# Linear attention and two FFN layers in fp32r: four units ahead of the first FFN block

### What does this kernel compute?

```python
# attention: B=4, H=8, S=768, D=48, a state per head that decays by alpha
for t in range(S):
    state = alpha[:, :, t, :, None] * state + np.einsum('bhd,bhe->bhde', k[:, :, t], v[:, :, t])
    y[:, :, t] = np.einsum('bhd,bhde->bhe', q[:, :, t], state)
x = y.transpose(0, 2, 1, 3).reshape(3072, 384)
h = x @ w_in                                    # 384 -> 2048
x = (np.maximum(h, 0) + a * np.minimum(h, 0)) @ w_out     # 2048 -> 384
h = x @ w_in2                                   # the second layer
g = np.where(h >= 1, h, np.where(h <= -1, 0, (h + 1) ** 2 / 4))
out = g @ w_out2
```

### Which lines change?

The first layer gets six blocks of four units in place of 2, 2, 4, 4, 4, 4, 4. Units 0 to 3 are finished before the FFN, in buffers that units 0 and 1 used; VectorE works their parts in a new order. The two pairs of the next block are laid over the 16 steps of block 0 at places of their own. Warm-up matmuls go from 24 to 14 and filling matmuls are placed anew. Loads are reordered. The last output tile is copied and stored in two halves, the second from ScalarE's queue.

```diff
-FIRST = (2, 2, 4, 4, 4, 4, 4)
+FIRST = (4, 4, 4, 4, 4, 4)
...
+BEGUN = FIRST[0]
-PIECES = ((("prod", 13), ("inv", 12), ("scale", 11)), (("prod", 10), ("inv", 9), ("scale", 8)))
-FIRST_PIECES = ((("prod", 12), ("inv", 11), ("scale", 10)), (("prod", 9), ("inv", 8), ("scale", 7)))
-FIRST_LAGS = (("scores", 5), ("keys", 4), ("mix", 2), ("turn", 0))
-for _p in range(1, UNITS // 2):
-    _turn = 12 + 8 * (_p - 1)
+PIECES = ((("prod", 12), ("inv", 11), ("scale", 10)), (("prod", 9), ("inv", 8), ("scale", 7)))
+FIRST_STEPS = {
+    2: ((("scores", 5), ("keys", 6), ("mix", 7), ("turn", 8)),
+        ((("prod", 0), ("inv", 0), ("scale", 1)), (("prod", 1), ("inv", 2), ("scale", 3)))),
+    3: ((("scores", 10), ("keys", 11), ("mix", 12), ("turn", 13)),
+        ((("prod", 4), ("inv", 5), ("scale", 6)), (("prod", 6), ("inv", 7), ("scale", 8)))),
+}
+for _p in range(BEGUN // 2, UNITS // 2):
+    _turn = 4 + 8 * (_p - 2)
...
-ORDER = ("turn", "scores", "keys", "prod", "inv", "scale", "mix")
+ORDER = ("turn", "scores", "keys", "scale", "prod", "inv", "mix")
 FIRST_PLAN = [("keys", 0), ("scores", 0), ("sums", 0), ("keys", 1), ("scores", 1), ("outputs", 0), ("outputs", 1),
-              ("turn", 0), ("turn", 1), ("sums", 1)]
-WARM = 24
-FILL = {("sums", 0): 4, ("sums", 1): 1}
+              ("sums", 1), ("turn", 0), ("turn", 1), ("keys", 2), ("scores", 2), ("outputs", 2), ("sums", 2), ("turn", 2),
+              ("keys", 3), ("scores", 3), ("outputs", 3), ("turn", 3), ("sums", 3)]
+WARM = 14
+FILL = {("sums", 0): 4, ("turn", 1): 6, ("turn", 2): 5, ("sums", 3): 1}
...
@@ scalar
+                if n == BLOCKS - 1 and m == KT - 1:
+                    c, h = SIZES[n] // 2, width(n) // 2
+                    nc.scalar.activation(y_of(n, m)[:, 0:c], y_ps[m][:, 0:h].rearrange("p (c t) -> p c t", t=CHUNK),
+                                         ACT.Copy).then_inc(y_copied[m], 1)
+                    nc.scalar.activation(y_of(n, m)[:, c:], y_ps[m][:, h:].rearrange("p (c t) -> p c t", t=CHUNK),
+                                         ACT.Copy).then_inc(last_copied, 1)
+                    act.wait_ge(last_copied, 1)
+                    t = CHUNK * STARTS[n] + h
+                    act.dma_start(out[m][:, t:t + h].rearrange("p (c t) -> p c t", t=CHUNK), y_of(n, m)[:, c:]).then_inc(stored, 16)
+                    return
...
             split_w(0)
             split_w(1)
             copy_k(1)
-            split_w(2)
-            split_w(3)
             copy_outputs(0)
             copy_outputs(1)
             turn_hi(0)
             turn_hi(1)
+            split_w(2)
+            copy_k(2)
+            split_w(3)
+            copy_outputs(2)
+            turn_hi(2)
+            copy_k(3)
+            copy_outputs(3)
+            turn_hi(3)
             split_w(4)
...
@@ vector
-            for u in range(2):
+            def decay(u):
                 running_product(u)
                 inverse(u)
                 scale_k_q(u)
+
+            def masks(u):
+                for e in range(2):
+                    mask(u, e)
+
+            decay(0)
+            decay(1)
             dve.wait_ge(causal_set, 2)
             dve.wait_ge(state_cleared, 1)
-            for u in range(2):
-                for e in range(2):
-                    mask(u, e)
+            masks(0)
             dve.wait_ge(slopes_loaded, 16)
             nc.vector.tensor_scalar(slopes[:], slopes[:], -1.0, 1.0, ALU.mult, ALU.add).then_inc(slopes_set, 1)
+            masks(1)
             update_state(0)
+            decay(2)
             turn_lo(0)
             turn_lo(1)
             update_state(1)
+            masks(2)
+            decay(3)
+            turn_lo(2)
+            masks(3)
+            update_state(2)
+            turn_lo(3)
+            update_state(3)
...
```

More of the change, by code:

```diff
@@ L41 @@
 SCAN = PAIRS * SEG
+BEGUN = FIRST[0]
 PLAN = {}
 SCORED_AT = {}
-PIECES = ((("prod", 13), ("inv", 12), ("scale", 11)), (("prod", 10), ("inv", 9), ("scale", 8)))
-FIRST_PIECES = ((("prod", 12), ("inv", 11), ("scale", 10)), (("prod", 9), ("inv", 8), ("scale", 7)))
 LAGS = (("scores", 6), ("keys", 4), ("mix", 2), ("turn", 0))
-FIRST_LAGS = (("scores", 5), ("keys", 4), ("mix", 2), ("turn", 0))
-for _p in range(1, UNITS // 2):
-    _turn = 12 + 8 * (_p - 1)
-    _lags, _pieces = (FIRST_LAGS, FIRST_PIECES) if _p == 1 else (LAGS, PIECES)
-    SCORED_AT[_turn - _lags[0][1]] = _p
+PIECES = ((("prod", 12), ("inv", 11), ("scale", 10)), (("prod", 9), ("inv", 8), ("scale", 7)))
[7 more added lines that the diff above has]
+    _turn = 4 + 8 * (_p - 2)
+    _stages, _pieces = FIRST_STEPS.get(_p) or (tuple((x, _turn - lag) for x, lag in LAGS),
+                                               tuple(tuple((x, _turn - lag) for x, lag in one) for one in PIECES))
+    SCORED_AT[_stages[0][1]] = _p
     for _i in range(2):
-        for _stage, _lag in _lags + _pieces[_i]:
-            PLAN.setdefault(_turn - _lag, []).append((_stage, 2 * _p + _i))
-ORDER = ("turn", "scores", "keys", "prod", "inv", "scale", "mix")
+        for _stage, _step in _stages + _pieces[_i]:
+            PLAN.setdefault(_step, []).append((_stage, 2 * _p + _i))
+ORDER = ("turn", "scores", "keys", "scale", "prod", "inv", "mix")
 FIRST_PLAN = [("keys", 0), ("scores", 0), ("sums", 0), ("keys", 1), ("scores", 1), ("outputs", 0), ("outputs", 1),
-              ("turn", 0), ("turn", 1), ("sums", 1)]
-WARM = 24
-FILL = {("sums", 0): 4, ("sums", 1): 1}
+              ("sums", 1), ("turn", 0), ("turn", 1), ("keys", 2), ("scores", 2), ("outputs", 2), ("sums", 2), ("turn", 2),
+              ("keys", 3), ("scores", 3), ("outputs", 3), ("turn", 3), ("sums", 3)]
+WARM = 14
+FILL = {("sums", 0): 4, ("turn", 1): 6, ("turn", 2): 5, ("sums", 3): 1}
 def plan_of(step):
@@ L181, in build_program @@
         y_done = [sem(f"y_done{m}") for m in range(KT - 1)]
+        last_copied = sem("last_copied")
         y_copied = [sem(f"y_copied{m}") for m in range(KT)]
@@ L238, in scores_bank @@
         def scores_bank(u, e, s):
-            if u < 2:
-                return (a_ps, y_ps)[u][e]
+            if u < BEGUN:
+                return (a_ps, y_ps)[u % 2][e]
             return a_ps[e] if u % 2 == 0 else (t_ps, h_ps[s % 2])[e]
         def outputs_bank(u):
-            return (a_ps, y_ps)[u][0] if u < 2 else a_ps[u % 2]
+            if u == BEGUN - 1:
+                return y_ps[2]
+            return (a_ps, y_ps)[u % 2][0] if u < BEGUN else a_ps[u % 2]
         def sums_of_pair(u):
             half = PAIRS * HD
-            bank, at = ((h_ps, y_ps)[u][1], 0) if u < 2 else (t_ps, half * (u % 2))
+            bank, at = ((h_ps, y_ps)[u % 2][1], 0) if u < BEGUN else (t_ps, half * (u % 2))
             return bank[:, at:at + half].rearrange("p (h d) -> p h d", h=PAIRS)
         def scored(u, e):
-            return 2 * u + e + 1 if u < 2 else 4 * (u // 2) + (2, 0)[u % 2] + e + 1
+            return 2 * u + e + 1 if u < BEGUN else 4 * (u // 2) + (2, 0)[u % 2] + e + 1
         def masked_at(u, e):
-            return 2 * u + e + 1 if u < 2 else 4 * (u // 2) + ((3, 4), (2, 1))[u % 2][e]
+            return 2 * u + e + 1 if u < BEGUN else 4 * (u // 2) + ((3, 4), (2, 1))[u % 2][e]
         def pair_masked(u):
-            return 2 * u + 2 if u < 2 else 4 * (u // 2) + 4
+            return 2 * u + 2 if u < BEGUN else 4 * (u // 2) + 4
         def h_bank(s):
@@ L270, in turn_bank, with turn_of_last @@
         def turn_bank(u):
-            return (t_ps, y_ps[2])[u] if u < 2 else a_ps[u % 2]
-        def turn_of_second(m):
-            return ((y_ps[2], a_ps[0], a_ps[1])[m])[:, 0:P]
+            return (t_ps, y_ps[2])[u % 2] if u < BEGUN else a_ps[u % 2]
+        def turn_of_last(m):
+            return ((y_ps[0], a_ps[0], a_ps[1])[m])[:, 0:P]
         def att_of(u):
@@ L324, in _ @@
             load_v(1)
[L325 to L329, removed]
             load_alpha(2)
             load_qk(2)
-            for i in range(7, 9):
-                load_weights(i)
+            load_weights(0)
+            load_weights(1)
+            sp.dma_start(slopes[:], alpha).then_inc(slopes_loaded, 16)
             load_alpha(3)
             load_qk(3)
-            for i in range(9, RAW_FIRST):
-                load_weights(i)
+            load_weights(2)
             load_v(2)
             load_v(3)
+            for i in range(3, 5):
+                load_weights(i)
+            load_alpha(4)
+            load_qk(4)
+            load_alpha(5)
+            load_qk(5)
+            for i in range(5, RAW_FIRST):
+                load_weights(i)
+            load_v(4)
+            load_v(5)
             for i in range(RAW_FIRST, FT):
                 load_weights(i)
-            for u in range(4, UNITS, 2):
+            for u in range(BEGUN + 2, UNITS, 2):
                 for load in (load_alpha, load_qk, load_v):
@@ L351, in _ @@
                     sp.wait_ge(y_copied[m], n + 1)
-                    sp.dma_start(out[m][:, t:t + width(n)].rearrange("p (c t) -> p c t", t=CHUNK),
```

(50 more changed lines are left out.)

### What does the profiler show before the change?

One profiled execution on the slowest core, in us unless ns is written; L12 is line 12 of the kernel. 1 busy time (PEld: TensorE's weight loads), 2 busy tenths in 40 slices (PEclk: granted clock), 3 DMA queues, 4 the chain that ended last, 5 costly groups with the idle time before them and its releaser, 6 DMA issues.

```text
span 898.2 us, 14308 instructions
## 1 busy us (share of the span) xinstructions
PE 889.9 (99%) x5746; PEld 754.1 (84%) x5746; DVE 443.3 (49%) x617; ACT 299.4 (33%) x563; POOL 298.6 (33%) x267
## 2 busy tenths in 40 slices
PE   9999999999999999999999999999999999999998
PEld 8899988888888888888888888888888888888886
DVE  6997865656566565641255633333333333333332
ACT  4544332233223222322344432232332232322222
POOL 4433222323223222322243343343343343343332
PEclk9999999999999999999999999999999999999999
DMA  9622112012020202002023000100100100100101
GB/s 301 201 81 76 46 41 80 29 52 68 13 80 1 80 1 80 19 1 71 1 89 104 20 1 1 36 1 0 36 1 1 36 0 1 36 1 0 36 1 35
DMA packets 32002, 39.46 MB, mean 44 GB/s; under 512 B 2112, under 2 KB 25152, under 8 KB 31936
## 3 DMA queue, kind: packets, MB, share of 16 engines
q1 hardware_dynamic: 31696, 38.44, 14.1%
q10 hardware_dynamic: 240, 0.11, 0.0%
HBM read 33.82 MB, written 4.72 MB: 43 GB/s over the span
## 4 chain that ended last, share of the span: by engine, by line
PE 94%; DVE 1%; issue 1%; ACT 0%; DVEq 0%
PE y_ps L835 14%; PE y_ps L836 14%; PE y_ps L837 14%; PE h_ps L835 10%; PE h_ps L837 10%; PE h_ps L836 10%; PE a_ps L835 3%; PE a_ps L836 3%; PE a_ps L837 3%; PE a_ps L778 2%; PE a_ps L770 2%; PE t_ps L835 1%; PE t_ps L836 1%; PE t_ps L837 1%; PE t_ps L753 1%; PE a_ps L753 1%
## 5 line engine op out<-in xcount | busy, mean ns | idle before, releaser
L392 POOL TENSOR_TENSOR g_lo<-g,g_hi 128x512 fp32r<-128x512 f32 (+1 forms) x208 | 254.8, 1225 | 582.1 <-ACT g_hi L484 581.2
L835 PE MATMUL y_ps<-g_lo,w_hi 128*128 128x512 f32 (+1 forms) x624 | 233.1, 374 | 0.6 <-POOL g_lo L392 0.5
L836 PE MATMUL y_ps<-g_hi,w_hi 128*128 128x512 f32 (+1 forms) x624 | 232.5, 373 | 0.0
L837 PE MATMUL y_ps<-g_hi,w_lo 128*128 128x512 f32 (+1 forms) x624 | 232.5, 373 | 0.0
L477 ACT ACTIVATE g<-h_ps 128x512 f32<-128x512 f32 (+1 forms) x151 | 83.5, 553 | 352.8 <-PE h_ps L837 348.7
L651 DVE SCALAR_TENSOR_TENSOR g<-g 128x512 f32<-128x512 f32 x96 | 66.5, 692 | 227.6 <-ACT g L477 227.6
L835 PE MATMUL h_ps<-x_lo,w_hi 128*128 128x512 f32 (+1 forms) x453 | 170.3, 376 | 1.6 <-DVE att L593 0.8
L837 PE MATMUL h_ps<-x_hi,w_lo 128*128 128x512 f32 (+1 forms) x453 | 166.3, 367 | 0.0
L836 PE MATMUL h_ps<-x_hi,w_hi 128*128 128x512 f32 (+1 forms) x453 | 166.1, 367 | 0.0
L644 DVE SCALAR_TENSOR_TENSOR g<-g,slopes,h_ps 128x512 f32<-128x512 f32 (+1 forms) x112 | 74.7, 668 | 133.2 <-ACT g L477 132.4
L835 PEld LDWEIGHTS y_ps<-g_lo,w_hi 128*128 128x128 f32 x624 | 117.4, 188 | 22.3 <-issue 1.5
(11 more groups left out here) (104 smaller groups left out, 804.9 us busy)
## 6 DMA issues: line engine op xcount, KB each, us to landing
qk_sb<-qk SPq DMA_DIRECT2D x24, 448.0 KB, 5.0
y_all<-w SPq DMA_DIRECT2D x16, 384.0 KB, 10.8
alpha_sb<-decays SPq DMA_DIRECT2D x23, 224.0 KB, 3.5
v_sb<-v SPq DMA_DIRECT2D x24, 192.0 KB, 2.9
y<-y_all SPq DMA_DIRECT2D x18, 256.0 KB, 2.8
qk_sb<-w SPq DMA_DIRECT2D x8, 384.0 KB, 3.0
alpha_sb<-w SPq DMA_DIRECT2D x4, 384.0 KB, 3.8
att<-w SPq DMA_DIRECT2D x4, 384.0 KB, 2.9
```

Of the source, the lines that this page charges most:

```text
L392: nc.gpsimd.tensor_tensor(g_lo[:, s % G_RING, 0:w_], g32[:, s % G32_RING, 0:w_], g_hi[:, s % G_RING, 0:w_].bitcast(F32), ALU.subtract).the ...
L835: nc.tensor.matmul(out_, wh, lo, start=start, stop=False)
L836: nc.tensor.matmul(out_, wh, hi, start=False, stop=False)
L837: last = nc.tensor.matmul(out_, wl, hi, start=False, stop=stop)
```

### How fast was the old version?

| | us |
|---|---|
| median of 3 runs (lowest to highest) | 898.91 (898.76 to 899.74) |
| the profiled execution / its span | 899.91 / 898.2 |
| TensorE (PE) busy | 889.9 (99%) |
| VectorE (DVE) busy | 443.3 (49%) |
| ScalarE (ACT) busy | 299.4 (33%) |
| GpSimd (POOL) busy | 298.6 (33%) |
| PE idle, waiting for anything, sum of the listed waits | 4.0 |

### What was predicted before the run?

TensorE was taken to bound the kernel, so time is the FFN's start plus TensorE work behind it: 898.9 - 16.0 + 13.5 - 0.2 = 896.2 us. Predicted 896.3 us, range 893.6 to 899.6.

### Did it help?

Slower: a run takes 0.61% more time than it did.

The changed kernel takes 905.15 us (median of 4, 903.92 to 905.57) against 899.33 us (median of 4) before: a ratio of 1.0061, 95% interval 1.0049 to 1.0073. It is 5.8 us slower. Taken again later beside other runs of the kernel before, it took 903.39 against 899.57 us, ratio 1.0044 (1.0030 to 1.0057). The profiled executions, from which the rows come, are 903.92 us (span 902.2) and 899.91 us (span 898.2): 4.0 us apart.

What follows compares the result with a forecast made beforehand.

Steps and rivals of the forecast that it cites:

- wide steps leave VectorE room: In block 0 of the FFN: only 1.5 us of the stalls stay, so 4.5 us are saved.
- the later start: In the prologue, ordered by VectorE: first FFN matmul at about 32 us, 13.5 us later.
- The saving behind the start: From the first FFN matmul on: wider matmuls, two units less and fewer stalls together save 16 us.
- the wider matmuls: In the FFN: 288 matmuls of 512 columns replace 576 of 256, 65.2 us for 69.1 us, 3.9 us saved.
- the two units that leave: Attention of units 2 and 3 moves before the FFN; at 3.8 us of TensorE each, 7.6 us saved behind the start.
- stalls of the narrow blocks: In the narrow blocks, where VectorE is full: TensorE stalls estimated at 6 us, of which 4.5 us are saved.
- The split last store: At the end of the kernel: storing the last output in two halves gives perhaps 0.2 us.
- The other side: Idle TensorE, fallen clock or missed handover in the prologue, FFN at 35 us, block 0 stalls kept: 902 us; slower 0.17.

### Why was the prediction wrong?

The forecast was 896.3 us (893.6 to 899.6), faster; measured were 905.15 us, slower than before. The kernel is bound by TensorE, and its time is the start of the FFN plus what TensorE does behind it. That frame held: in the profiled executions the start moved by +16.7 us, the part behind it by -12.7 us, the tail by nothing, and these add up to the +4.0 us of the last matmul. The forecast had +13.5, -16.0 and -0.2 us. So of the 7.7 us between its sum of 896.2 us and the profiled 903.9 us, 3.3 us lie behind the start, 3.2 us in the start and 0.2 us in the tail; the last 1.0 us is that the profiled execution before took 899.9 us and the sum began from a median of 898.9 us.

- **The step that failed most: that wide steps leave VectorE room, so that only 1.5 us of stalls stay.** The attention work laid over block 0 was taken to fit between its wide steps. On average it does, but VectorE works its list in order, and the change put a scan that is not urgent ahead of masks that are. TensorE waited 2.0 us for them and then ran at the lower clock. With that one scan moved one step later, alone, the kernel took 900.31 us instead of 905.15 us (903.39 us when measured again), and the part behind the start shrank from 862.9 to 859.4 us. This is the main cause of the measured outcome: 3.5 us of the 4.0 us by which the changed kernel was slower in the profiled executions. It does not bring the forecast gain; that was lost in the later start. With the wait filled by idle matmuls, so that only the clock was mended, the part behind the start fell by 1.6 us; the fallen clock is nearly half of the loss, the wait itself the rest.
- **The saving behind the start: right, once that wait is gone.** It was put at 16 us, 3.9 for the wider matmuls, 7.6 for the two units that leave, 4.5 for stalls of the narrow blocks. With the scan moved it is 875.6 - 859.4 = 16.2 us. Only the sum was tested; how it divides into the three was not. The traces say this much of the third: the gaps between neighbouring FFN matmuls beyond their usual pace add up to about 4 us from 18 to 84 us in the kernel before, where the forecast had put 6 us, and to about 1 us from 35 to 100 us with the scan moved (estimates from the start times, as some records can be missing).
- **The later start: mis-sized by 3.2 us.** It was forecast at 32 us, 13.5 us later, and came at 35.06 us, 16.7 us later. The sum had added VectorE's work as if it never waited; VectorE stood four times, 4.0 us together. It stood 1.37 us for the slopes (the activation's 8 KB of parameters; 1.04 to 3.08 us in other executions), whose load had moved behind the loads of unit 2 and was issued at 8.7 us instead of 5.0 us; with the instruction on them put at the end of the prologue the start was 1.4 us earlier. TensorE, idle for 2.3 us during unit 2's decays, ran unit 2's outputs at half clock; with the idle stretch filled the start was 1.1 us earlier in the trace, though the whole time (903.04 us) was not clear of the changed kernel's own runs (903.10 to 905.57 us). With both, and the scan moved, it came at 33.3 us, and VectorE still waited 2.3 us for scores. The advice that follows for such a sum: where two engines hand work to each other twice for each unit, add the handovers.
- **The split last store, put at 0.2 us, gave nothing**: 4.25 us from the last matmul to the end before, 4.26 after. The two half copies on ScalarE ended 1.09 us after the start of the last matmul, the whole copy before after 1.03 us.
- **The other side was named, and priced too low.** An idle TensorE, a fallen clock, a start at 35 us and a crowded block 0 were said to end at 902 us, with a chance of 0.17 for slower. All four came. Its own terms add up to more than was said: a start at 35 us (16.6 us later), a saving of 11.5 us, without the 4.5 us of stalls, and 0.2 us for the store give 903.8 us, and the profiled execution took 903.9 us. That the two agree so well is in part luck, as the stalls that came were not those of the narrow blocks but one wait of 2.0 us and the fallen clock behind it, and the forecast had put a fallen clock only into the prologue.

With the scan, the slopes and the idle stretch all repaired the kernel takes 898.58 us, ratio 0.9995 (0.9986 to 1.0005) to the kernel before. So, repaired this far, the geometry of six equal blocks is worth nothing or next to nothing: 16 us saved behind the start are paid for with 15 us of later start, because two more units are worked with nothing beside them to keep TensorE busy. This is not its limit: the filling in that kernel held TensorE and VectorE longer than the gap needed (VectorE's wait for unit 2's scores grew from 0.73 to 1.48 us), and a shorter one was not tried.

The medians differ by 5.8 us in the first group of runs, 3.8 us in the second. The traces explain 4.0 us; the executions of the changed kernel had mean granted clocks between 0.994 and 0.996, those of the repaired one between 0.998 and 1.00. That the clock falls further and the slopes land later in some executions fits the rest of the spread, but this is not shown: the unprofiled ones have no trace.

### What carries over to other kernels?

On an engine that works in order, look for what stands ahead of the instruction the bottleneck waits for next, not at its mean load: with VectorE 98% busy, one scan placed a step too early cost 3.5 us. When work is moved in front of the main loop, charge it with everything that only hides inside the loop, and count a wait of TensorE with the slow matmuls behind it. If such a wait can't be removed, matmuls that change nothing in it win back the clock's part.

### What did the runs show of the hardware?

Inside the FFN the granted clock fell behind a single idle stretch of 2.0 us: after 61.8 to 63.8 us without a matmul it went from 1.00 to 0.51 and stayed down past 67.5 us, although TensorE worked again from 63.8 us on. It fell in the same place in all four traces that kept the wait unfilled, and in none of the three that removed or filled it. In the prologue it fell behind shorter ones too. With the slopes put late, TensorE's longest wait before its clock fell at 22 to 24 us was 1.1 us:

```profile
19.98 0.57 PE L785 MATMUL t_ps<-ident,qk_sb 112*128 112x112 f32 x4 [1.09 <-DVE x_lo L670]
...
22.00:24.00 2.00, 1.53 (x21) 1.56 (x23) 2.00 (x3) 0.00 (x0) 0.00 (x0) 0.58 1.01 268
```

With all three repairs waits of 1.2 and 0.8 us passed with the clock at 1.00. The Trainium skill, "TensorE: Matmul & The Clock Gate", section "HAM oscillation — how this bites in real kernels", describes a kernel whose TensorE waits 3 to 5 us for data in every pass and begins each pass at the lower clock. The fall behind a wait agrees, with 0.42 us between wide matmuls against 0.226 us; but the waits ahead of a fall are shorter here, 2.0 us in the FFN and no more than 1.1 us in that prologue, and for this kernel the measured ones count.

VectorE's instructions with both inputs in SBUF stretch when they meet a subtraction of GpSimd: the scan of unit 6 took 2.33 us beside a subtraction of 1.29 us, and 1.22 us when it was moved to where GpSimd was idle; a scaling took 0.69 us alone and 1.80 us beside such a subtraction. The Trainium skill, "SBUF — State Buffer", section "SBUF: two separate sides", calls the ports that the two share an exclusive lock rather than a split of bandwidth; the 1.1 us by which the scan grew, most of the 1.29 us, agrees with that.
